# 64 bytes of padding before the large tiles, so that two groups of SBUF tiles start at the same offset modulo 512 bytes

**Trace summary.** The page is one execution under the profiler, slowest core; times in us unless marked ns, Lnnn a source line. Parts: engine busy times, 40 slices in busy tenths (PEclk is TensorE's granted clock), DMA queues, the critical chain, the costliest instruction groups (busy, mean ns, idle before and its releaser), DMA issues.

```text
span 676.0 us, 8560 instructions
## 1 busy us (share of the span) xinstructions
PE 663.9 (98%) x3480; PEld 552.0 (82%) x3480; DVE 248.2 (37%) x488; ACT 241.8 (36%) x439; POOL 16.4 (2%) x17
## 2 busy tenths in 40 slices
PE   6999999999999999999999999999999999999998
PEld 5887888888888899888888888888788888888886
DVE  0796333241111311411114113127764645546452
ACT  2587444222222322222222222245553544435342
POOL 0000000000000000000000008000000000000000
PEclk9999999999999999999999999999999999999999
DMA  8952323200000000000000003101000000000001
GB/s 324 415 232 76 111 94 94 62 1 0 1 0 1 1 1 1 2 0 1 0 1 0 1 1 124 32 1 62 17 16 32 16 31 17 31 17 16 31 16 47
DMA packets 9397, 32.58 MB, mean 48 GB/s; under 512 B 1168, under 2 KB 1296, under 8 KB 8848
## 3 DMA queue, kind: packets, MB, share of 16 engines
q1 hardware_dynamic: 9360, 32.05, 13.2%
HBM read 27.33 MB, written 4.72 MB: 47 GB/s over the span
## 4 chain that ended last, share of the span: by engine, by line
PE 93%; DMA 3%; DVE 3%; issue 0%; ACT 0%; DVEq 0%
PE bank L287 25%; PE bank L289 24%; PE bank L288 24%; PE bank L415 4%; PE bank L413 4%; PE bank L414 4%; DMA kvt<-kv_pairs 3%; PE bank L428 2%; PE bank L304 2%; PE bank L318 1%; PE bank L328 1%; DVE xs_lo L672 0%; DVE solu L780 0%; DVE w2out_lo L821 0%; DVE xs_hi L670 0%
## 5 line engine op out<-in xcount | busy, mean ns | idle before, releaser
L725 DVE TENSOR_TENSOR g_lo<-gb,g_hi 128x512 fp32r<-128x512 f32 (+1 forms) x80 | 54.2, 678 | 279.3 <-ACT g_hi L507 279.3
L500 ACT ACTIVATE gb<-bank 128x512 f32<-128x512 f32 (+1 forms) x80 | 44.6, 557 | 277.0 <-PE bank L289 277.0
L287 PE MATMUL bank<-xs_hi,win_hi 128*128 128x512 f32 (+1 forms) x320 | 119.8, 374 | 0.2
L287 PE MATMUL bank<-g_hi,wout_hi 128*128 128x512 f32 (+1 forms) x320 | 119.5, 374 | 0.0
L289 PE MATMUL bank<-g_hi,wout_lo 128*128 128x512 f32 (+1 forms) x320 | 118.9, 371 | 0.0
L289 PE MATMUL bank<-xs_hi,win_lo 128*128 128x512 f32 (+1 forms) x320 | 118.4, 370 | 0.0
L288 PE MATMUL bank<-xs_lo,win_hi 128*128 128x512 f32 (+1 forms) x320 | 117.8, 368 | 0.0
L288 PE MATMUL bank<-g_lo,wout_hi 128*128 128x512 f32 (+1 forms) x320 | 117.8, 368 | 0.0
L289 PEld LDWEIGHTS bank<-g_hi,wout_lo 128*128 128x128 f32 x320 | 60.2, 188 | 11.7
L287 PEld LDWEIGHTS bank<-xs_hi,win_hi 128*128 128x128 f32 x320 | 60.2, 188 | 11.7 <-DVE xs_lo L672 1.5
L289 PEld LDWEIGHTS bank<-xs_hi,win_lo 128*128 128x128 f32 x320 | 60.0, 188 | 11.5
(11 more groups left out here) (69 smaller groups left out, 658.1 us busy)
## 6 DMA issues: line engine op xcount, KB each, us to landing
stage<-w_in SPq DMA_DIRECT2D x12, 512.0 KB, 3.5
stage<-w_out SPq DMA_DIRECT2D x12, 512.0 KB, 3.6
kvt<-kv_pairs SPq DMA_DIRECT2D x8, 640.0 KB, 11.7
qs<-qt SPq DMA_DIRECT2D x4, 1152.0 KB, 9.5
out<-ot SPq DMA_DIRECT2D x18, 256.0 KB, 2.0
kvt<-kv_pairs SPq DMA_DIRECT2D x8, 512.0 KB, 13.2
gl<-g_ln SPq DMA_DIRECT2D x1, 512.0 KB, 5.0
ident<-ident_in SPq DMA_DIRECT2D x1, 64.0 KB, 9.9
```

Of the source, the lines that this page charges most:

```text
L287: nc.tensor.matmul(dst, w_hi, x_hi, start=start, stop=False)
L500: nc.scalar.activation(gb[s % 2][:, 0:n], h_ps[s % 4][:, 0:n], ACT.Mish).then_inc(g_done, 1)
L725: vec.tensor_tensor(g_lo[s % 2][:, 0:n], gb[s % 2][:, 0:n], g_hi[s % 2][:, 0:n], ALU.subtract).then_inc(glo_done, 1)
```

**Starting point.**

- measured time, median of 3 runs: 677.59 us (677.36 to 677.73)
- span of the profiled execution: 676.0 us
- TensorE matmul busy: 663.9 us, 98% of the span
- TensorE weight load busy: 552.0 us, 82%
- VectorE busy: 248.2 us, 37%
- ScalarE busy: 241.8 us, 36%
- share of TensorE in the chain that ended last: 93% (DMA 3%, VectorE 3%)
- mean granted TensorE clock: 0.999 of full speed

**Reference program.**

```python
kv  = einsum('bhsd,bhse->bhde', k, v)            # batch 4, heads 8, seq 576, head dim 64
out = einsum('bhsd,bhde->bhse', q, kv)
x   = out / sqrt(mean(out*out) + 1e-6) * g_norm  # -> (2304 tokens, 512)

h = x @ w_in                                     # 512 -> 2048
x = (h * tanh(softplus(h))) @ w_out              # 2048 -> 512

h = x @ w2_in                                    # 512 -> 1024
solu = h * softmax(h)
x = layernorm(solu) * g_ln @ w2_out              # 1024 -> 512
```

**Patch.**

```diff
         rsq = sb("rsq", [P, H])
         rc = sb("rc", [P, H])
         rf = sb("rf", [P, H])
+        sb("gap", [P, 16])
 
 
         ra = ExitStack()
```

**Estimate beforehand.** The prediction took TensorE to bound the kernel, its matmuls busy for 98% of the span. Its sum was 677.59 + 0 us; it predicted 677.4 us, with a range of 675.0 to 680.0 us.

**Outcome.** The edit saved 1.3% of the run time.

The changed kernel takes 668.77 us (668.24 to 668.91) beside 677.48 us for the kernel before on the same chip: a ratio of 0.987, 95% interval 0.9856 to 0.9884. That is 8.7 us less, from 64 bytes that nobody reads.

A forecast was written before the change was run, and what follows sets the result against it.

The forecast's parts named there:

- its sum was 677.59 + 0: Whole kernel: 677.59 us with 0 us added for the change; the prediction then stated 677.4 us.
- What bounds the kernel: Whole span: TensorE bounds it, matmuls busy for 98% at a granted clock of 0.999, named waits about 8 us.
- the 1 us that the prediction allowed: Attention loads into kvt and qs at the start: the 7.1 us waited on them changes by under 1 us.
- What the change can act through: Whole kernel: no instruction added or removed; only the address at which an engine or DMA meets a tile can act.
- an equal and an unequal offset pace alike within some 1%: Second and third stage: up 0.230, down 0.231, down2 0.232 us a matmul, so both operands at 128 should pace alike.
- the 0.2% of the forecast: Whole time: within 0.2% got chance 0.60, faster by over 0.2% 0.20, slower by over 0.2% 0.20.
- The rival named, that the addresses set the pace: up and up2: equal offsets are slower, losing about 1.4 to 2.8 us, about 679.7 us; slower by over 0.2%: 0.20.
- The mirror case: Large products: 64 is the bad offset, giving back about as much, near 675.5 us; faster by over 0.2%: 0.20.

**Why the prediction was wrong.**

The prediction was no change: 677.4 us, with a range of 675.0 to 680.0 us (its sum was 677.59 + 0, and no term stands for the 0.2 us between). The measured time is 668.77 us. The main cause of the outcome: nearly every 128x512 matmul of the large products now starts 0.2267 us after the one before, where the mean of a call had been 0.230 to 0.233 us, because the operand that moves and the one that is loaded as weights start at the same offset modulo 256 bytes. With the split weights, `g` and `lt` 256 bytes off x, the kernel took 668.83 us; with 128 bytes, 676.34 us; with all of them equal but at an odd multiple of 64, 669.07 us.

**What bounds the kernel: right.** TensorE was busy for 98% of the span at full clock, in both profiles, and its waits on the attention tiles went from 7.1 to 6.6 us, within the 1 us that the prediction allowed. Nearly all the gain is in TensorE's own pace: its busy time fell by 8.7 us and the kernel's time by 8.7 us.

**What the change can act through: right.** The prediction said that only addresses change, and that the question is whether a matmul's pace depends on the offsets of its operands. It does.

**The step that failed: "an equal and an unequal offset pace alike within some 1%", and both at 128 will do the same.** It compared the mean of a call whose operands start 64 bytes apart (0.230 us a matmul) with the mean of a call whose operands start alike (0.231 us), and took the likeness for a proof that the offset has no effect. But the two kinds of call ran in turn, and the call with equal operands was slow at its start because it followed the other kind. When in the changed kernel only the output weights of the second stage were moved by 64 bytes, the two kinds changed places: the call with unequal operands took 2.80 us, slow to its end, and the one with untouched, equal operands 2.75 us, slow at its start and at 0.227 us from the seventh matmul on. A control that runs between disturbed neighbours is no control.

The evidence against the step was in the trace of the kernel before. The last product of the third stage, with both operands at 64, comes down to the floor in the second half of its 24 matmuls, in the timeline of that kernel:

```profile
524.03 0.39 PE L288 MATMUL bank<-w2out_lo,lt_hi 128*128 128x512 f32 x1
...
527.25 0.39 PE L287 MATMUL bank<-w2out_hi,lt_hi 128*128 128x512 f32 x1
527.47 0.39 PE L288 MATMUL bank<-w2out_lo,lt_hi 128*128 128x512 f32 x1
527.70 0.39 PE L289 MATMUL bank<-w2out_hi,lt_lo 128*128 128x512 f32 x1
527.93 0.39 PE L287 MATMUL bank<-w2out_hi,lt_hi 128*128 128x512 f32 x1
528.15 0.39 PE L288 MATMUL bank<-w2out_lo,lt_hi 128*128 128x512 f32 x1
528.38 0.39 PE L289 MATMUL bank<-w2out_hi,lt_lo 128*128 128x512 f32 x1
```

From 527.25 to 528.38 are 5 steps, 0.226 us each, while the product after it, 64 bytes apart, takes 5.60 / 24 = 0.233 us a matmul. Averaging that call to 0.232 us hid the floor. It also took in the call's first step, from 523.72 to 524.03 us: 0.31 us, which the changed kernel has too. "Within 1%" was also too coarse: the matmuls fill some 619 us of the second and third stage, so 1% of them is 6 us, more than four times the 0.2% of the forecast.

**The rival named, that the addresses set the pace: right in that, wrong in sign and size.** Its case was that equal offsets are the slower kind, at 679.7 us. They are the faster kind. The mirror case, in which 64 is the bad offset and about 2 us come back (675.5 us), had the sign right and the cause wrong: with every operand at an odd multiple of 64 bytes the kernel is as fast as the changed one. Its size was too small because it counted the difference between two slow calls, 0.001 to 0.002 us, and not their distance from the floor. By that distance the sum would have been: 64 calls of each kind with 512 tokens at 45 and 50 ns give 2.9 + 3.2 us, 18 calls of the third stage's first product at 5.60 - 5.44 = 0.16 us give 2.9 us, together 9.0 us. The traces show 5.32 us for the second stage and 2.96 us for the third; in the block of 256 tokens, which this sum leaves out, `up` takes 1.44 us a call and took 1.42 us before.

**Where the 8.7 us came from.** In the profiled runs the second stage is shorter by 5.32 us, the third by 2.96 us. The first stage is 0.62 us shorter, and how much of that is the change is not shown. It took 53.62 and 53.67 us in the two kernels whose attention tiles stand where they stood, and 52.95 to 53.31 us in the five whose attention tiles were moved by 64 bytes or more; each is one execution. The second and third stage of the kernel with 256 bytes between the starts are those of the changed kernel within 0.05 us.

**What stays open.** The runs show that the distance between the two starts sets the pace; they do not show where inside the chip the two reads meet. The trace has the load of the next weights beginning within 5 ns of nearly every matmul's start and lasting 188 ns, so both reads are under way together, before and after. The Trainium skill, "SBUF — State Buffer", section "Who interferes with whom", gives TensorE two independent read ports, one for the moving operand and one for the weights, and says that "PE and ACT never wait on anyone". By that rule the padding would change nothing, which is what I forecast. The measurement differs: 668.77 us against 677.48 us, with the pace following the distance between just these two operands. Why a constant distance of 64 bytes has two paces, 2.75 and 2.80 us a call, is open too, and so is why 256 columns gain from it. No kernel tried a distance below 64 bytes between the operands of a large product, or one of 192.

**What to carry to other kernels.**

Where TensorE is the bound and each fp32r matmul of 512 columns loads its own weights, let the stationary and the moving tile start at the same offset modulo 256 bytes; here a gap of 64 bytes was worth 1.3%. With 256 columns measure first: there the equal starts were the slower ones. Look for it in the distance between the starts of matmuls: a run of them that repeats one figure may be at its floor (here 0.2267 us for 512 columns), and figures that wander by 5 to 10 ns in a fixed pattern say that something is lost; here it was the layout. A steady figure alone is no proof of the floor: a constant 64 bytes ran at 233, 233 and 234 ns for a whole block. Judge a suspected effect against the lowest pace of the same shape anywhere in the trace, never against a neighbour that shares the queue, and turn a per cent of the pace into microseconds of the whole before calling it nothing.

**What the runs showed that was not expected.**

- The loss outlives its cause. After a call with unequal operands, a call with equal ones needs some matmuls to come down to 0.227 us: ten in `down` of the kernel before, six in `up` when only the second stage's output weights were moved, three in `down` with 128 bytes between x and its weights. The figures are the same in nearly every call, in the second of these 231 231 236 228 232 231 ns.
- For 256 columns the sign turns. With equal starts a call of 12 takes 1.44 us, 0.120 us a matmul; with a constant 64 bytes between them, in both products of the second stage, 1.36 us, 0.113 us a matmul.
- With that constant distance of 64 bytes the pace of a 512-column call has two levels in one execution, 2.75 and 2.80 us, and the times of single runs spread over 3.0 us, where those of the kernel before beside them spread over 1.2 us. That the levels make the spread is likely, but only one execution was traced.
- VectorE and ScalarE hardly cared: the 128x512 subtraction that makes `g_lo` on VectorE took 741 ns before and 745 ns after, and the activation that makes `gb` on ScalarE 601 and 598 ns.
- The loads of the attention tiles may care. The pieces of 512 KB into `kvt` took a median of 13.2 and 13.1 us from issue to landing in the two kernels that leave this tile in its place, and 11.8 to 12.5 us in the five that move it. Each is one execution, and no run was made to test it.
